# Expert up product as a main and a cross half side by side, with a copy and an add ahead of the relu

## The diff under test

The expert up product takes the form that the down product has: per 128 inputs, one matmul of 432 columns (high weights times high and low rows, into both halves of the bank) and one of 216 (low weights times high rows, into the second half). ScalarE copies the second half to SBUF, VectorE adds the first half to it in SBUF, and the relu and the rest are taken from that sum. TensorE may reuse the bank when the add is done (before: when the rest was made).

```diff
+        h_sum = act_out[:, 0, :].rearrange("p (i n) -> p i n", n=WIDE)
+        h_cross = act_out[:, 1, :].rearrange("p (i n) -> p i n", n=WIDE)
...
                     def hidden():
-                        act.wait_ge(up_done, STEPS1 * p + f + 1)
-                        nc.scalar.activation(h_two[:, f % HBUF, 0, 0:WIDE], up_ps[:, f % 2, 0:WIDE], ACT.Relu
+                        act.wait_ge(sum_done, STEPS1 * p + f + 1)
+                        nc.scalar.activation(h_two[:, f % HBUF, 0, 0:WIDE], h_sum[:, f % 2, :], ACT.Relu
                                              ).then_inc(h_hi_done, 1)
...
+                    act.wait_ge(up_done, STEPS1 * p + f + 1)
+                    nc.scalar.copy(h_cross[:, f % 2, :], up_ps[:, f % 2, WIDE:2 * WIDE]).then_inc(cross_done, 1)
                     hidden()
...
                 for f in range(STEPS1):
+                    dve.wait_ge(cross_done, STEPS1 * p + f + 1)
+                    nc.vector.tensor_tensor(h_sum[:, f % 2, :], up_ps[:, f % 2, 0:WIDE], h_cross[:, f % 2, :],
+                                            ALU.add).then_inc(sum_done, 1)
                     dve.wait_ge(h_hi_done, STEPS1 * p + f + 1)
-                    nc.vector.scalar_tensor_tensor(h_two[:, f % HBUF, 1, 0:WIDE], up_ps[:, f % 2, 0:WIDE], 0.0,
+                    nc.vector.scalar_tensor_tensor(h_two[:, f % HBUF, 1, 0:WIDE], h_sum[:, f % 2, :], 0.0,
                                                    h_two[:, f % HBUF, 0, 0:WIDE].bitcast(F32), ALU.max, ALU.subtract
                                                    ).then_inc(h_lo_done, 1)
...
                     if f >= 2:
-                        pe.wait_ge(h_lo_done, STEPS1 * p + f - 1)
+                        pe.wait_ge(sum_done, STEPS1 * p + f - 1)
...
-                        last = product(up_ps[:, f % 2, 0:width], w_hi[:, f, 0, cs], w_lo[:, f, 0, cs],
-                                       x_two[:, c, 0, 0:width], x_two[:, c, 1, 0:width], c == 0, c == DC - 1)
+                        last = beside(up_ps[:, f % 2, :], w_hi[:, f, 0, cs], w_lo[:, f, 0, cs], x_two[:, c, :, :],
+                                      width, c == 0, c == DC - 1)
```

More of the change, by code:

```diff
@@ L249, in build @@
         lo_done = sem("lo_done")
+        cross_done = sem("cross_done")
+        sum_done = sem("sum_done")
         block_turn = sem("block_turn")
```

## What the kernel has to compute

```python
def _moe_ref(x, w_gate, w1, w2, capacity):
    logits = x @ w_gate
    expert_idx = np.argmax(logits, axis=1)
    ...
    h = np.maximum(np.einsum('ecd,edf->ecf', disp, w1), 0.0)
    y = np.einsum('ecf,efd->ecd', h, w2)
    ...
    out[i] = gate_w[i] * y[expert_idx[i], pos[i]]
```

## Where the time went without the edit

| what | value |
|---|---|
| time, median of 3 | 591.07 us (591.0 to 594.05) |
| the profiled execution's time, its span | 590.01 us, 587.8 us |
| TensorE matmul busy in the span | 533.6 us (91%) |
| VectorE busy in the span | 305.0 us (52%) |
| ScalarE busy in the span | 259.4 us (44%) |
| 200 to 225 us, in the expert passes: TensorE, VectorE, ScalarE busy | 25.00, 19.55, 17.29 of 25 us |
| granted clock, 200 to 225 us | 1.00 |
| start of the row transposes, four passes apart | 170.03 and 255.80 us |

### Profiler output for the unedited kernel

One profiled execution on the slowest core, in us unless ns is written; L12 is line 12 of the kernel. 1 busy time (PEld: TensorE's weight loads), 2 busy tenths in 40 slices (PEclk: granted clock), 3 DMA queues, 4 the chain that ended last, 5 costly groups with the idle time before them and its releaser, 6 DMA issues.

```text
span 587.8 us, 9392 instructions
## 1 busy us (share of the span) xinstructions
PE 533.6 (91%) x3312; PEld 480.5 (82%) x3312; DVE 305.0 (52%) x590; ACT 259.4 (44%) x457; POOL 97.5 (17%) x95
## 2 busy tenths in 40 slices
PE   4999998019999999999986999999999999999993
PEld 4999997019999999999985888887888887888882
DVE  1355565506778767867862534444534444444421
ACT  1344553105656756756662433444433444443320
POOL 3122221201303303303317100002000002000002
PEclk9999998558999999999997999999999999999998
DMA  9768861107485476476461741233232233210001
GB/s 192 136 178 216 217 161 37 61 7 249 143 306 190 143 293 214 148 263 238 158 234 7 140 143 72 74 141 117 98 143 71 75 139 124 95 66 0 0 0 71
DMA packets 53772, 78.80 MB, mean 134 GB/s; under 512 B 43255, under 2 KB 43255, under 8 KB 46576
## 3 DMA queue, kind: packets, MB, share of 16 engines
q1 hardware_dynamic: 49680, 71.32, 38.7%
q0 software_dynamic: 3248, 6.79, 3.3%
q10 hardware_dynamic: 816, 0.29, 0.2%
HBM read 73.18 MB, written 6.35 MB: 135 GB/s over the span
## 4 chain that ended last, share of the span: by engine, by line
PE 89%; issue 4%; DMA 3%; DVE 2%; ACT 1%; POOL 1%; POOLq 0%; SPq 0%; DVEq 0%; ACTq 0%
PE up_ps L873 12%; PE up_ps L874 12%; PE up_ps L875 12%; PE acc_ps L880 9%; PE acc_ps L873 7%; PE acc_ps L874 7%; PE acc_ps L875 7%; PE acc_ps L881 4%; PE y_ps L809 4%; PE sc_ps L780 4%; PE qk_ps L771 2%; PE st_ps L798 2%; PE tp_ps L867 2%; PE y_ps L792 2%; PE rt_ps L830 1%
## 5 line engine op out<-in xcount | busy, mean ns | idle before, releaser
L622 DVE TENSOR_TENSOR w_lo<-stage,w_hi 128x1024 fp32r<-128x1024 f32 x112 | 142.5, 1279 | 0.0
L465 ACT CAST w_hi<-stage 128x1024 fp32r<-128x1024 f32 x112 | 115.9, 1042 | 0.0
L744 DVE TENSOR_TENSOR act_out<-up_ps,act_out 128x512 f32<-128x512 f32 x48 | 33.2, 692 | 138.4 <-ACT act_out L535 138.4
L535 ACT ACTIVATE act_out<-up_ps 128x512 f32<-128x512 f32 x48 | 28.7, 598 | 152.3 <-PE up_ps L875 152.3
L873 PE MATMUL up_ps<-mid_hi,w_lo 128*128 x192 | 75.8, 395 | 8.5 <-issue 6.9
L880 PE MATMUL acc_ps<-h_two,w_hi 128*128 128x432 f32 x256 | 82.4, 374 | 0.0
L874 PE MATMUL up_ps<-mid_lo,w_hi 128*128 x192 | 75.4, 393 | 0.0
L875 PE MATMUL up_ps<-mid_hi,w_hi 128*128 x192 | 75.4, 393 | 0.0
L873 PE MATMUL acc_ps<-w_hi,h_two 128*128 128x512 f32 x192 | 74.7, 389 | 0.0
L874 PE MATMUL acc_ps<-w_lo,h_two 128*128 128x512 f32 x192 | 74.7, 389 | 0.0
L875 PE MATMUL acc_ps<-w_hi,h_two 128*128 128x512 f32 x192 | 74.7, 389 | 0.0
(11 more groups left out here) (120 smaller groups left out, 781.3 us busy)
## 6 DMA issues: line engine op xcount, KB each, us to landing
stage<-experts SPq DMA_DIRECT2D x32, 1024.0 KB, 5.5
stage<-dense SPq DMA_DIRECT2D x24, 1024.0 KB, 4.8
q_in<-q SPq DMA_DIRECT2D x12, 256.0 KB, 5.0
k_in<-k SPq DMA_DIRECT2D x12, 256.0 KB, 5.3
v_in<-v SPq DMA_DIRECT2D x12, 256.0 KB, 5.3
token_rows<-x_wt SPq DMA_DIRECT2D x12, 256.0 KB, 4.6
rows<-token_rows,pick POOLq DMA_INDIRECT x18, 5.1
ct<-consts ACTq DMA_DIRECT2D x1, 264.5 KB, 4.0
```

Source lines behind the costliest of these rows:

```text
L465: nc.scalar.copy(w_hi[:, ring, :, :], src).then_inc(hi_done, 1)
L535: nc.scalar.activation(act_out[:, f % 2, :], up_ps[:, f % 2, :], ACT.Sigmoid).then_inc(sig_done, 1)
L622: nc.vector.tensor_tensor(w_lo[:, ring, :, :], src, w_hi[:, ring, :, :].bitcast(F32), ALU.subtract).then_inc(lo_done, 1)
L744: nc.vector.tensor_tensor(act_out[:, f % 2, :], up_ps[:, f % 2, :], act_out[:, f % 2, :], ALU.mult).then_inc(silu_done, 1)
```

## Forecast, written ahead of the run

TensorE bounds the expert passes before; after, VectorE's series makes a pass 18.9 plus about 3.5, some 22.4 us against 21.4. About 1 us more for each of 8 passes, 7 to 8 us, gives 598.5 us, range 590 to 604.

## On the chip

Run time went up by 2.6%.

The changed kernel takes 607.38 us (median of 4, 605.20 to 610.84) where the kernel before takes 591.93 us: ratio 1.0261, 95% interval 1.0204 to 1.0319. It is slower by about 15.5 us. (A fourth run moved the median before from 591.07 to 591.93 us.)

What follows compares the result with a forecast made beforehand.

Steps and rivals of the forecast that it cites:

- TensorE's gain: Expert passes: cheaper up products remove about 0.1 us per step, 6 to 7 us of TensorE's path over 8 passes.
- the place of the wait and the series behind it: End of each pass: last down products wait for step 7's rest, behind VectorE's add, relu, rest and split in series.
- the size of a pass: Expert pass: 18.9 us until the last down products may run plus about 3.5 us, some 22.4 us against 21.4.
- The step: VectorE's step in a pass: 0.46, 0.42, 0.34 and 1.13 us in series, together 2.35 us where it was 1.47.
- the six steps of the sum: VectorE's steps before step 6 of a pass: six of 2.35 us, 14.1 us in all.
- Step 0: First step of a pass: priced like the other ordinary steps at 2.35 us, with 0.42 us from relu to rest.
- The tail from the rest of step 7 to the next pass's first add: Pass end: five down pairs 1.5 us, next up product 1.2 and 0.3 of drain, copy 0.4: about 3.5 us.
- The clock: Expert passes: granted clock 1.00 in the kernel before; the sum has no term for a loss of clock.

## Looking back

### Why the direction was right and the size too small

In a step VectorE adds the two halves of the up product, ScalarE makes the relu of the sum, VectorE makes the rest (the sum's positive part less the relu's rounded value) and then splits a weight piece.

**The main cause.** The change makes the expert passes wait for VectorE. The new matmuls are cheaper as planned: with the side-by-side form alone, without copy and add, the kernel took 585.8 us against 592.4, and a pass 20.84 us against 21.5. The added copy and add cost more than that: with them and the old three matmuls the kernel took 604.7 us, and a pass 23.35 us, the same as the changed kernel's undisturbed 23.3. VectorE's step grew from 1.47 to 2.38 us, because add, relu (on ScalarE), rest and weight split follow each other in series, and VectorE sits idle 0.48 us in every step for the relu. A pass starts with three up products back to back and holds a step with two splits, so VectorE ends it late, and TensorE waits up to 1.95 us for the hidden tile of step 7, once in each pass: 14.6 us over the 8 passes, where it waited for none before.

**Right: TensorE's gain.** Forecast were 0.1 us per step, 6 to 7 us in all; the form alone gave 6.6 us between the medians, of which 5.3 us show in the passes of its trace.

**Right: the place of the wait and the series behind it.** The forecast put the wait at the last down products of each pass. With the weight split put between add and rest, so that the relu runs under it, the same work took 593.1 us, and with that order in steps 1 to 6 alone 591.2 us, where the changed kernel takes 607.4: the order of VectorE's work carries about three quarters of the 21.6 us between 585.8 (the new matmuls alone) and 607.4. The other quarter goes with the added operations in that order too, as short delays of TensorE behind VectorE's results around the end of a pass.

**Wrong: the size of a pass, forecast at some 22.4 us, about 1 us more for each of 8 passes.** The forecast for the kernel was 598.5 us with a range to 604; it came to 607.4. This is the step that failed: VectorE's series over a pass was summed to 22.4 us, and an undisturbed pass takes 23.3 us, 0.9 more. Three of the sum's terms were too small, and a loss of clock had no term:

- The step: 2.38 us, not 2.35, which is 0.2 us over the six steps of the sum. The relu now reads SBUF instead of PSUM and takes 0.42 us instead of 0.38. The Trainium skill's page "VectorE: DVE Perf Modes", section on the TRN2 errata, gives ScalarE a fixed part of 224 cycles for SBUF to SBUF against 172 from PSUM. By its 1.2 GHz the difference is an estimated 0.043 us; the 0.033 us here (means of 0.417 and 0.384) are of that size.
- Step 0: the rest now takes both inputs from SBUF, and falls under GpSimd's addition in SBUF; it took 0.87 us instead of 0.42. The forecast left GpSimd out, though the trace before has a weight split of 2.24 us instead of 1.21 under the same addition. The Trainium skill's page "SBUF — State Buffer", section "Who interferes with whom", says that a VectorE instruction with two SBUF inputs contends with a GpSimd instruction that reads SBUF; the trace agrees, with 0.87 us under the addition and 0.42 us outside it.
- The tail from the rest of step 7 to the next pass's first add: 3.8 us, not 3.5. The forecast ended it with ScalarE's copy of the next up product; it ends with VectorE's own four accumulator operations.

The changed kernel's VectorE and GpSimd rows for the last two (first the end of the rest of step 7, then the next pass's first add):

```profile
201.35 0.42 DVE L728 SCALAR_TENSOR_TENSOR h_two<-act_out,h_two 128x256 fp32r<-128x256 f32 x1 [0.48 <-ACT h_two L506]
...
203.94 1.53 DVE L743 TENSOR_TENSOR out_sb<-acc_ps,mid_hi 128x256 f32<-128x256 f32 x3 [0.23 <-ACT out_sb L534]
205.58 0.42 DVE L725 TENSOR_TENSOR act_out<-up_ps,act_out 128x256 f32<-128x256 f32 x1
206.49 0.87 DVE L728 SCALAR_TENSOR_TENSOR h_two<-act_out,h_two 128x256 fp32r<-128x256 f32 x1 [0.48 <-ACT h_two L506]
...
204.55 2.52 POOL L410 TENSOR_TENSOR mid_lo<-out_sb 128x512 f32 x2 [18.36 <-DVE out_sb L743]
```

- The clock: the forecast held it at full. After three of the eight waits TensorE ran for a while at 1.2 instead of 2.4 GHz (a mean granted clock of 0.93 over 24.3 us is 3.4 us at half, as an estimate), and each such pass took 24.3 us instead of 23.3: 3 us. In the kernel with the old matmuls and the added work the longest of these waits was 1.4 us, no pass of its trace lost clock, and the time was 604.7 us, 2.6 us below the changed kernel.

Together: 0.2, 0.45 and 0.3 us a pass are 0.95, times 8 is 7.6 us; with the clock's 3 us that makes 10.6 on top of the 7 to 8 forecast, 2 to 3 us more than measured. The sum counts all 8 passes in full, but VectorE falls behind only in the course of the first: from its transposes to the next ones it took 18.8 us, against 19.7 before. The forecast also set its 22.4 us against a pass of 21.4 us before; it took that from two starts of unlike rows (170.03 us is no start of a matmul, 255.80 us that of a weight load). The transposes' first matmuls start at 169.87 and 255.88 us, which is 21.5 us a pass, so the forecast's own sum gave 0.9 us a pass, not 1.

### What to carry to other kernels

When a change moves work from the busiest engine to a half idle one, add up the other engine's series for one step and one whole pass, with each handover to a third engine in it, and compare that with the busiest engine's step: a share of 52% left no room here, since 0.9 us more in a 1.47 us step, with passes that start in a burst and end on a fixed dependency, was enough. Where an engine must wait for another's answer, put independent work between question and answer: the same instructions in another order gave back 16 of the 21.6 us. Then look again at what the moved work now stands ahead of: GpSimd's addition stretched the split of step 0 in the kernel before as well, and that cost TensorE nothing until the rest stood behind it.

### What the runs showed of the hardware that I had not expected

- The granted clock fell from 2.4 to 1.2 GHz after waits of only 1.89 to 1.95 us, in three passes in which TensorE had otherwise been busy almost without a gap; and waits of 1.95 us in two other passes left it at full. Where the longest wait was 1.4 us (old matmuls, added work) no pass of the trace showed a drop; one of that kernel's four runs, at 610.86 us and a mean granted clock of 0.949 against 0.956 to 0.957 in the others, has no trace. What decides it was not tested.
- VectorE's operations with both inputs in SBUF stretch under GpSimd's addition: 1.22 to 2.25 us for the weight split, 0.42 to 0.87 us for the rest. An operation that takes one input from PSUM did not: in the changed kernel the add at 205.58 us took its usual 0.42 us while GpSimd was busy.
- The gap of "issue" before the first dense matmul was 6.9 us in the trace before, 8.2 us with the form alone, 7.7 us with the added work alone, and 11.3 to 11.4 us in the three traces that have both. In all of them the queue that the profile calls instruction moves one to three transfers in the gap. Each is one profiled execution; whether the timed runs have it, and why, stays open.
